# The transposes of y of a pair's second tile, moved from the middle of the first product to the end of the step before

### Which function is being tuned?

```python
# layer 1 (layer 2 has a second gate, eom = sigmoid(x @ w_output_gate), as a further factor)
logits = x @ w_gate + modality_bias[modality_id]
e_idx = argmax(logits, axis=1)
gate_w = softmax(logits)[arange(N), e_idx]
for e in range(8):
    mask = e_idx == e
    h = maximum(x[mask] @ w1[e], 0.0)              # 512 -> 1024
    out[mask] = gate_w[mask, None] * (h @ w2[e])   # 1024 -> 512
```

### Which lines change?

In the odd steps whose tile n-2 is the second of a pair, the four transposes of y of that tile are issued at the beginning of the step, which is directly behind the transposes of the relu values of the step before, and no longer between the two halves of the first product. ScalarE's copy of them moves ahead of its relu accordingly. Steps with tiles that may be empty (`not sure(n)`) had this order already.

```diff
@@ ScalarE
                 group_end = ends_group(n - 2)
                 if now and sure(n):
-                    relu_half(n)
                     if group_end:
                         copy_yt(n - 2)
+                    relu_half(n)
                     round_x(n + 1)
@@ TensorE
                 group_end = ends_group(n - 2)
-                if group_end and not sure(n):
+                if group_end:
                     y_transposed(n - 2)
-                if now and sure(n) and group_end:
-                    first_of(n, lambda: y_transposed(n - 2))
-                    x_transposed(n + 1)
-                elif now and sure(n):
+                if now and sure(n):
                     first_of(n, {TILES: lambda: rank2(GROUPS - 2), TILES + 2: last_rank}.get(n))
                     x_transposed(n + 1)
```

### What does the profiler show before the change?

The page is one execution under the profiler, slowest core; times in us unless marked ns, Lnnn a source line. Parts: engine busy times, 40 slices in busy tenths (PEclk is TensorE's granted clock), DMA queues, the critical chain, the costliest instruction groups (busy, mean ns, idle before and its releaser), DMA issues. The chain is left out here.

```text
span 1448.4 us, 35152 instructions
## 1 busy us (share of the span) xinstructions
PE 1406.9 (97%) x10822; PEld 1201.7 (83%) x10822; DVE 773.3 (53%) x1395; ACT 595.5 (41%) x1044; POOL 514.5 (36%) x574
## 2 busy tenths in 40 slices
PE   7999999999899999999999999789999999999997
PEld 6999999999778888888888888668888888888886
DVE  4888888898865233244533234556223454344352
ACT  5888887888414222232422223313112233223231
POOL 3445554555542323332432333542222222222221
PEclk9999999999999999999999999899999999999999
DMA  5544444448344111133322122443211442343211
GB/s 131 121 109 104 113 102 106 109 121 227 108 161 161 38 37 46 41 93 88 116 83 38 45 40 93 98 146 129 77 45 49 148 161 95 104 152 103 95 43 36
DMA packets 180856, 141.67 MB, mean 98 GB/s; under 512 B 131131, under 2 KB 149947, under 8 KB 180160
## 3 DMA queue, kind: packets, MB, share of 16 engines
q1 hardware_dynamic: 156976, 92.43, 22.5%
q0 software_dynamic: 19936, 46.42, 11.4%
q10 hardware_dynamic: 3760, 0.33, 0.2%
HBM read 105.92 MB, written 32.67 MB: 96 GB/s over the span
## 5 line engine op out<-in xcount | busy, mean ns | idle before, releaser
L1774 PE MATMUL bank<-wts,hh 128*128 (+1 forms) x1280 | 326.8, 397 | 1.3 <-ACT hh L882 1.0
L1774 PEld LDWEIGHTS bank<-wts,hh 128*128 128x128 f32 x1280 | 235.1, 189 | 55.0 <-issue 9.2
L1757 PE MATMUL bank<-wts,xh 128*128 (+1 forms) x640 | 260.8, 407 | 10.9 <-issue 6.6
L882 ACT ACTIVATE hh<-bank 128x512 fp32r<-128x512 f32 x160 | 87.0, 595 | 428.5 <-PE bank L1804 428.4
L1759 PE MATMUL bank<-wts,xl 128*128 (+1 forms) x640 | 253.0, 395 | 0.0
L1758 PE MATMUL bank<-wts,xh 128*128 (+1 forms) x640 | 252.1, 394 | 0.0
L1382 DVE TENSOR_SCALAR ys<-bank,pair 128x512 f32<-128x512 f32 x80 | 60.0, 751 | 288.1 <-PE bank L1774 288.0
L1774 PE MATMUL bank<-wts,hl 128*128 (+1 forms) x640 | 171.8, 390 | 0.0
L1372 DVE TENSOR_SCALAR hid<-bank 128x512 f32<-128x512 f32 x80 | 55.2, 690 | 205.7 <-PE bank L1759 205.2
L661 POOL DMA_INDIRECT out<-ys,pair x40 | 40.6, 1016 | 324.2 <-DVE ys L1382 296.4
L661 POOL DMA_INDIRECT x_tokens<-ys,pair x43 | 43.7, 1016 | 315.5 <-DVE ys L1382 301.7
(11 more groups left out here) (297 smaller groups left out, 2335.8 us busy)
## 6 DMA issues: line engine op xcount, KB each, us to landing
raw<-in_moe_w SPq DMA_DIRECT2D x52, 1024.0 KB, 7.8
ks<-in_k SPq DMA_DIRECT2D x64, 128.0 KB, 3.0
qs<-in_q SPq DMA_DIRECT2D x64, 128.0 KB, 3.7
vs<-in_v SPq DMA_DIRECT2D x64, 128.0 KB
x_tokens<-xo SPq DMA_DIRECT2D x32, 256.0 KB, 2.7
wts<-raw POOLq DMA_DIRECT2D x4, 1024.0 KB, 9.3
xin<-x_tokens,pair POOLq DMA_INDIRECT x86, 4.2
bins<-pair,idx POOLq DMA_INDIRECT x83, 4.0
```

Of the source, the lines that this page charges most:

```text
L882: eng.activation(hh[:, half * 4:half * 4 + 4, :].rearrange("p a n -> p (a n)"), src[:, :], ACT.Copy).then_inc(s_hh, 1)
L1757: eng.matmul(dst[:, :], xh[:, c, :], wh, start=c == 0, stop=False)
L1774: last = eng.matmul(b_y[:, :], h_[:, c, :], wts[:, bass.ds(p_, 1), s_, at:at + D], start=c + m + s_ == 0, stop=c + m == FC)
```

### How fast was the old version?

| | |
|---|---|
| median of 3 runs | 1446.94 us (1446.63 to 1447.67) |
| the profiled execution's own time, and its span | 1450.22 us, 1448.4 us |
| TensorE matmul, weight load | 97% and 83% of the span busy |
| VectorE, ScalarE, GpSimd | 53%, 41%, 36% |
| mean granted TensorE clock | 0.988 |
| transposes of y (L1814) | 160 matmuls, from 413.0 to 928.8 us of the span |

### What was expected?

TensorE was taken to bound the kernel where the change acts. Net 0.21 - 0.05 = 0.16 us a step, 17 times 2.7 us, plus about 1 us estimated, gave 1450.7 us, range 1447.8 to 1454.0.

### Did it help?

About level: a run takes 0.40% more time than it did.

The changed kernel takes 1453.02 us (median of 6 runs, 1451.51 to 1454.6), the kernel before in the same comparison 1447.31 us (1445.86 to 1448.56). The ratio is 1.0040 with a 95% interval of 1.0027 to 1.0053, which is 3.9 to 7.7 us: slower by over 0.2%, inside the stated range and near its upper end.

The account below looks back on a forecast made before the run.

Parts of the forecast that it names:

- The bound: Layer 1: TensorE, busy 97% of the span, bounds the kernel; whatever delays its queue there moves the end.
- The saving: First product, odd steps of layer 1: 0.45 us for the break removed, 0.40 added elsewhere, so about 0.05 us saved.
- The wait for y: Transposes of y in their new place: TensorE sits idle 0.21 us a step until VectorE has scaled y.
- The term that was too small: Layer 1: about 1 us added in all, for VectorE late with y through splitting weights and for issue behind a drained queue.
- The way to the other side: Odd steps: y in time in most, only 17 x 0.05 = 0.9 us less remains, 1446.0 us; chance of faster 0.04.

### Why was the prediction right, and one term too small?

**Main cause, shown.** y is not ready when TensorE reaches its transposes, and the instructions of the first product behind them are held up with it. Each odd step of layer 1 lasts 14.31 us instead of 13.87, 7.1 us over 16 steps, while the measured loss is 1453.02 - 1447.31 = 5.7 us (3.9 to 7.7). With the same transposes put behind the first three matmuls of the first product, 0.55 us later, the kernel took 1446.36 us, as before the change (1446.83). The forecast was 1450.7 us, in a range of 1447.8 to 1454.0. That the time fell inside owes something to the width of the range: the 7.1 us of the profiles, added to the 1446.94 us of the kernel before, would have come to its upper edge.

**The bound.** That TensorE bounds layer 1 and that nothing behind takes up a wait was right: the even steps kept 12.78 and 12.92 us to the hundredth, and every delay of an odd step reached the end of the layer (515.8 us before, 522.9 after, between the first and the last transposes of y).

**The saving.** That transposes directly behind other transposes save only some 0.05 us over a break in the product was right. Without the break the second half of the first product started 0.23 us behind the last matmul of the first half and not 0.59, and took 2.73 us to the next transposes and not 2.84 (557.72 to 560.56 before, by the row below), 0.47 us less in all.

```profile
560.56 0.60 PE L1709 MATMUL bank<-cst,xin 128*128 128x128 f32 x4
```

In the new place four transposes cost 0.40 us: with those of an older y, long ready, put there in addition and the others left between the halves, an undisturbed odd step took 14.27 us instead of 13.87. So 0.07 us is saved. That kernel as a whole took 1453.54 us, because in three steps the transposes waited for ScalarE, 6.3 us in all.

**The wait for y.** 0.21 us a step was forecast, from a later step that had the order already. The weight loads show just that (0.21 idle): the transposes of y start 1.01 us behind the first transpose of the relu values, where 0.79 would be free. With the semaphore instructions of the first product moved ahead of this wait, which leaves wait and saving and takes away most of the delay behind the wait, the odd steps last 14.03 us, 0.16 over the 13.87: the net that the prediction gave for these two terms, and the kernel took 1449.73 us, 2.9 over 1446.83, where the prediction had 2.7 for them.

**The term that was too small: "about 1 us, an estimate, for steps in which VectorE is late with y because it splits weights, and for issue behind a drained queue".** The prediction names no row that the 1 us is worked out from, and no run shows it as such. The first half of it is nothing: in 16 of the 17 steps y comes at the same moment, 1.00 to 1.01 us behind the first transpose of the relu values. Only in step 3 is VectorE late with it (the transposes start 1.54 us behind), and that step got no longer. The second half is larger than wait and saving together. In the kernel before, where the transposes of y come only behind the first half of the product, TensorE's queue ran the two semaphore instructions and the first address instruction of the first product at 552.6 to 552.8 us (rows in the last section). The second product was still on the array then (its last four matmuls start at 552.80), the first product starts at 554.51, and its weight load has no idle time before it:

```profile
552.80 1.08 PE L1774 MATMUL bank<-wts,hl 128*128 x4
...
554.49 0.19 PEld L1757 LDWEIGHTS bank<-wts,xh 128*128 128x128 f32 x1
```

So no time of the first product can be seen to go to these instructions there. In the changed kernel no row of the queue stands between 550.4 us and the end of VectorE's work on y (552.51), and it ran the same instructions behind that, at 552.6 to 552.8; the weight load is idle for 0.23 us, and in most steps the product starts 0.65 us behind the transposes of y instead of 0.40. With these 0.25 us go small gaps in the first half of the product (from its first start to its last 2.67 us in the step shown, 2.62 before); both together are 0.44 - 0.16 = 0.28 us a step, 16 x 0.28 = 4.5 us, where about 1 was allowed.

It could have been read in the trace of before: in step 37, which had the new order already, the weight load of the first product stood idle for another 0.41 us behind the wait of 0.21 us.

```profile
876.15 0.19 PEld L1757 LDWEIGHTS bank<-wts,xh 128*128 128x128 f32 x1 [0.41 <-issue]
```

The prediction took from that step only the 0.21. A branch runs there as well (63 ns, and the next semaphore instruction starts some 0.1 us behind its start), so not all of the 0.41 us carries over; in the changed kernel, with no branch, it is 0.23.

**The way to the other side** (y in time in most steps, 1446.0 us) did not come about. But the kernel with the transposes three matmuls later shows how near it was: y is late by 0.22 us for the array, and early enough 0.55 us later.

### What carries over to other kernels?

A wait on the engine that bounds the steps cost more than its length here: the semaphore and address instructions that the queue had run while the array was busy came behind it, 0.25 us on top of 0.21. With the semaphore instructions of the first product put ahead of the wait, the kernel took 1449.73 us and not 1453.02. So look in the trace not only at the wait but at the rows behind it, up to the point where the distances between starts are the usual ones again. And work whose input comes from another engine belongs behind enough independent work for the input and the instructions that follow; three matmuls were enough here (1446.36 us).

### What did the runs show of the hardware?

In the kernel before, TensorE's queue (PEldq in the rows, which hold its semaphore and address instructions) ran the wait of line 1785 1.8 to 2.0 us ahead of the first product that it opens, in each of the odd steps 5 to 35. In the changed kernel, where the weight load of the transposes waits for y first, it was 0.6 to 0.8 us. The rows of the first product's waits and semaphore increment (lines 1785 and 1786) and of its first address instruction (FUSED_REGOPS), kernel before (duration ns, first and last start), in one odd step of layer 1:

```profile
L1785 PEldq EVENT_SEMAPHORE  x1: 51/51/51, 552.6 to 552.6; - x1
L1786 PEldq EVENT_SEMAPHORE  x1: 51/51/51, 552.7 to 552.7; - x1
L1757 PEldq FUSED_REGOPS  x1: 151/151/151, 552.8 to 552.8; - x1
```

The matmul that they open starts at 554.51 there, 1.9 us later. In the kernel after, same view, with the last instruction ahead of the transposes of y (line 1810, a wait for an earlier copy by ScalarE; the wait for y is on the first weight load of the transposes):

```profile
L1810 PEldq EVENT_SEMAPHORE  x1: 51/51/51, 550.4 to 550.4; - x1
...
L1785 PEldq EVENT_SEMAPHORE  x1: 51/51/51, 552.6 to 552.6; - x1
L1786 PEldq EVENT_SEMAPHORE  x1: 51/51/51, 552.7 to 552.7; - x1
L1757 PEldq FUSED_REGOPS  x2: 51/101/151, 552.8 to 553.1; - x2
```

The queue ran the last instruction ahead of the transposes of y at 550.4, and went on at 552.6, when they began (552.57); the product starts at 553.22. That the times of line 1785 are alike in both is chance; what counts is their distance to the product, 1.9 us and 0.6. The semaphore instructions did not wait for something of their own: put ahead of the transposes of y (the kernel of 1449.73 us), they ran 2 us before these, and only the address instruction was held until the transposes began (552.72):

```profile
L1785 PEldq EVENT_SEMAPHORE  x1: 51/51/51, 550.6 to 550.6; - x1
L1786 PEldq EVENT_SEMAPHORE  x1: 51/51/51, 550.7 to 550.7; - x1
L1757 PEldq FUSED_REGOPS  x2: 51/101/151, 552.7 to 553.0; - x2
```

The queue stopped even with the transposes behind the first three matmuls of the product, the fastest of the changed orders: from the wait ahead of them (line 1812) to the next instruction, 549.8 to 550.9 us, which is just behind the end of VectorE's work on y (550.06 + 0.75 = 550.81).

```profile
L1812 PEldq EVENT_SEMAPHORE  x1: 51/51/51, 549.8 to 549.8; - x1
...
L1757 PEldq SEQ_ASSERT  x1: 18/18/18, 550.9 to 550.9; - x1
```

There the array had work until it reached the transposes of y at 551.42, and no idle time of it stands in the rows: the stop cost nothing that can be seen. In the changed kernel the array ran dry before the queue went on (0.21 us idle for y, then 0.23), and there the stop cost time.

In these three kernels the queue went on within 0.1 us of the end of VectorE's work on y: at 552.6 us in the changed kernel, where y was done at 552.51, at 552.7 in that of 1449.73 us (551.91 + 0.75 = 552.66), and at 550.9 here (550.81). So the stop goes with the wait for y: 2.2 us in the changed kernel, between lines 1810 and 1785. What in the queue makes it stop there, no run here shows.
